# An attention and two gated products: order of the weight preparation, of the loads and of the early stores around the end of the attention

### What does this kernel compute?

```python
q, k, v: (4, 8, 576, 64)                       # float32
# attention: sum of a pooled one (means of 4 rows) and a local one (|i - j| < 4)
out_d = softmax(scale * mean4(q) @ mean4(k).T) @ mean4(v);  out_up = repeat(out_d, 4)
out_local = softmax(where(|i - j| < 4, scale * q @ k.T, -1e9)) @ v
x = heads_to_columns(out_up + out_local)       # (2304, 512)
h = x @ w_in                                   # w_in (512, 2048)
x = (h - tanh(h)) @ w_out                      # w_out (2048, 512)
y = (sigmoid(x @ w_gate) * (x @ w_val)) @ w_out2   # w_gate, w_val (512, 1536)
```

### What was edited?

The second weight tile's raw load moves from unit 2 to unit 12 and the third's from behind the attention to unit 14. To free its slot, the `prob` tiles move to the room of the middle weights and products, and `prob_tr` to that of the second `c_sum`. The second tile's sums, high and low part move from units 6 to 8 behind the attention, and the third tile's high part on ScalarE from before the rest of the first quad to its end. The store of the second tile is no longer cut into early quarters but issued whole in the loop of the quads. q and k are loaded three units ahead instead of two. In each unit GpSimd does the sums of v before the denominators.

```diff
@@ -163,11 +163,12 @@
                 return t
         low, high = Room(MID + MID_BYTES, CSUM), Room(CSUM + 2 * GS + 2 * 4 * T, limit - base)
-        third = Room(RING + 2 * WIN_BYTES, RING + 3 * WIN_BYTES)
+        sums = Room(CSUM + GS, CSUM + 2 * GS)
         COLS = 2 * SLOTS + 4
         PROBS = 2 * SLOTS * KW
         qk = [high.tile(f"qk{i}", [P, 2, S]) for i in range(3)]
-        prob = [third.tile(f"prob{i}", [P, PROBS + 4]) for i in range(3)]
+        prob = []
         qk_down = high.tile("qk_down", [P, 2, SD])
         x_down = high.tile("x_down", [P, SD])
         band = high.tile("band", [P, 140], BF16)
@@ -179,15 +180,17 @@
         prob_tl = [low.tile(f"prob_tl{i}", [KW, 2, TURNED * P]) for i in range(2)]
         REST = HALF + 2 * SD
-        prob_tr = [third.tile(f"prob_tr{i}", [HALF, 2, REST]) for i in range(2)]
+        prob_tr = [sums.tile(f"prob_tr{i}", [HALF, 2, REST]) for i in range(2)]
         ident = low.tile("ident", [P, P])
         ident_b = low.tile("ident_b", [P, P], BF16)
-        zeros_b = low.tile("zeros_b", [P, 512], BF16)
+        zeros_b = high.tile("zeros_b", [P, 512], BF16)
         row_max = low.tile("row_max", [P, COLS])
         neg_max = low.tile("neg_max", [P, 4])
         row_sum = low.tile("row_sum", [P, COLS])
         row_den = low.tile("row_den", [P, COLS])
         row_inv = low.tile("row_inv", [P, COLS])
+        for i in range(3):
+            prob.append(low.tile(f"prob{i}", [P, PROBS + 4]))
         two_banks = [ctx.enter_context(nc.psum_tensor(f"banks{i}", [P, 1024], F32)) for i in range(4)]
         bank = [two_banks[i // 2][:, i % 2 * 512:i % 2 * 512 + 512] for i in range(8)]
@@ -381,14 +384,14 @@
             def kept_in_ready(n):
-                if n < 2:
-                    sp.wait_ge(s_early, 16 * 12)
+                if n < 1:
+                    sp.wait_ge(s_early, 16 * 8)
                 else:
-                    sp.wait_ge(s_kept[n % 3], 16 * len(range(n % 3 + (3 if n % 3 < 2 else 0), n + 1, 3)))
+                    sp.wait_ge(s_kept[n % 3], 16 * len(range(n % 3 + (3 if n % 3 < 1 else 0), n + 1, 3)))
             def kept_mid_ready(n):
                 if n < 1:
-                    sp.wait_ge(s_early, 16 * 12)
+                    sp.wait_ge(s_early, 16 * 8)
                 else:
                     sp.wait_ge(s_keptm[n % 3], 16 * len(range(n % 3 + (3 if n % 3 < 1 else 0), n + 1, 3)))
@@ -482,8 +485,8 @@
             load_qk(1)
             load_qk(2)
             for u in range(UNITS):
-                if 3 <= u + 2 < UNITS:
-                    load_qk(u + 2)
+                if u + 3 < UNITS:
+                    load_qk(u + 3)
                 load_v(u)
                 if u + 1 < UNITS:
                     load_v_four(u + 1)
@@ -491,24 +494,23 @@
                     load_raw(0)
                 if u == 1:
                     load_raw_mid(0)
-                if u == 2:
+                if 6 <= u < 10:
+                    keep_early(kept_in[0], flat_f32(win[0][:, :, :, :, :]), s_wlo, 1, u - 6)
+                if 10 <= u < 12:
+                    keep_early(kept_mid[0], flat_f32(mid[0][:, :, :, :]), s_mlo, 1, 2 * (u - 10))
+                    keep_early(kept_mid[0], flat_f32(mid[0][:, :, :, :]), s_mlo, 1, 2 * (u - 10) + 1)
+                if u == 12:
                     load_raw(1)
-                if 5 <= u < 9:
-                    keep_early(kept_in[0], flat_f32(win[0][:, :, :, :, :]), s_wlo, 1, u - 5)
-                if 9 <= u < 13:
-                    keep_early(kept_in[1], flat_f32(win[1][:, :, :, :, :]), s_wlo, 2, u - 9)
-                if 13 <= u < 15:
-                    keep_early(kept_mid[0], flat_f32(mid[0][:, :, :, :]), s_mlo, 1, 2 * (u - 13))
-                    keep_early(kept_mid[0], flat_f32(mid[0][:, :, :, :]), s_mlo, 1, 2 * (u - 13) + 1)
+                if u == 14:
+                    load_raw(2)
             sp.wait_ge(s_x, UNITS)
-            load_raw(2)
             for n in range(N1):
                 if 3 <= n + 2 < Q1:
                     load_raw(n + 2)
                 elif Q1 <= n + 2 < N1:
                     load_win(n + 2)
-                if 2 <= n + 1 < Q1:
+                if 1 <= n + 1 < Q1:
                     keep_win(n + 1)
                 if 1 <= n < Q1:
                     keep_mid(n)
@@ -603,7 +605,7 @@
                 pool.wait_ge(s_b, BLOCKS * (n - 2))
                 for old in ([n - 3] if n - 3 < Q1 else []) + [kept]:
                     if old < 1:
-                        pool.wait_ge(s_early, 16 * 12)
+                        pool.wait_ge(s_early, 16 * 8)
                     else:
                         pool.wait_ge(s_keptm[old % 3], 16 * len(range(old % 3 + (3 if old % 3 < 1 else 0), old + 1, 3)))
                 pool.dma_start(flat_f32(mid[n % 3][:, :, :, :]), kept_mid[kept]).then_inc(s_mid[n % 3], 16)
@@ -643,8 +645,8 @@
             for t in range(UNITS + 1):
                 if t > 0:
+                    value_sums(t - 1)
                     denominators(t - 1)
-                    value_sums(t - 1)
                     normalise(t - 1)
                 if t == 2:
                     weight_sums(0)
@@ -652,14 +654,12 @@
                     weight_low(0)
                 if t == 5:
                     plain_low(0)
-                if t == 6:
-                    weight_sums(1)
-                if t == 8:
-                    weight_low(1)
                 if t == 10:
                     x_sums(0)
                 if t == 13:
                     x_last_sum(0)
+            weight_sums(1)
+            weight_low(1)
             weight_sums(2)
             weight_low(2)
             for n in range(N1):
@@ -1125,6 +1125,8 @@
                     x_high(s, 5)
                 tanh(n, C21)
                 tanh(n, C12)
+                if n == 0:
+                    weight_high(2)
                 if n + 1 < Q1:
                     plain_high(n + 1)
                 if n == N1 - 1:
@@ -1145,8 +1147,6 @@
                 if t == 3:
                     weight_high(0)
                     plain_high(0)
-                if t == 7:
-                    weight_high(1)
                 if t == 11:
                     x_high(0, 1)
                     x_high(0, 7)
@@ -1166,7 +1166,7 @@
                     copy_local(t - 1, 1)
                 if t == UNITS:
                     copy_c(0, C22)
-            weight_high(2)
+                    weight_high(1)
             first_quad(0, skip=2)
             for n in range(1, N1):
                 first_quad(n)
```

### What does the profiler show before the change?

How to read it: one execution, slowest core, us unless ns; L and a number is a source line. 1 busy time by engine, 2 the same in 40 slices (tenths; PEclk the granted TensorE clock), 3 DMA queues, 4 the chain that set the end, 5 groups by cost and what they waited for, 6 DMA issues and landing times.

```text
span 956.8 us, 15644 instructions
## 1 busy us (share of the span) xinstructions
PE 907.6 (95%) x6056; PEld 847.9 (89%) x6056; DVE 577.3 (60%) x901; ACT 387.9 (41%) x750; POOL 297.8 (31%) x251
## 2 busy tenths in 40 slices
PE   7887876999999999999999999999999999999997
PEld 5666666998999999999999889999999999999996
DVE  7776733757686666856567655656544455544445
ACT  4775644445442333433235444444322234222221
POOL 5998636766111100103004555851300001000000
PEclk7887787999999999999999999999999999999999
DMA  7777625665764545454432466679775555575411
GB/s 205 213 216 203 192 63 199 248 247 218 296 233 156 209 165 198 165 198 173 192 105 70 178 264 263 270 282 369 279 286 213 217 216 216 214 284 210 199 45 67
DMA packets 46521, 197.01 MB, mean 206 GB/s; under 512 B 3984, under 2 KB 15600, under 8 KB 33776
## 3 DMA queue, kind: packets, MB, share of 16 engines
q1 hardware_dynamic: 42416, 166.66, 48.2%
q0 software_dynamic: 4032, 29.36, 8.0%
HBM read 139.90 MB, written 56.10 MB: 205 GB/s over the span
## 4 chain that ended last, share of the span: by engine, by line
PE 81%; POOL 5%; DVE 5%; ACT 3%; issue 3%; DMA 2%; SPq 0%; ACTq 0%; DVEq 0%; POOLq 0%
PE banks L787 42%; PE banks L855 18%; PE banks L971 16%; PE banks L765 1%; DMA qk<-in_k_dram 1%; ACT prob_d L1013 1%; DMA win_raw<-in_moe_w_in_dram 1%; POOL win L593 1%; PE banks L742 1%; PE banks L778 1%; ACT win L1035 1%; DVE x_op L1300 1%; POOL v_four L552 1%; DVE row_sum L1279 1%; PE banks L731 1%
## 5 line engine op out<-in xcount | busy, mean ns | idle before, releaser
L787 PE MATMUL banks<-x_op,pair 128*128 128x384 f32 x1512 | 278.5, 336 | 1.8 <-DVE cg_sum L1462 1.8
L787 PEld LDWEIGHTS banks<-x_op,pair 128*128 128x128 f32 x1512 | 266.7, 189 | 9.7 <-DVE cg_sum L1462 2.1
L855 PE MATMUL banks<-g_parts,mid 128*128 128x384 f32 x1152 | 228.4, 337 | 6.8 <-DVE x_all L1384 5.3
L787 PE MATMUL banks<-x_op,win 128*128 128x384 f32 x1008 | 203.7, 338 | 11.9 <-ACT c_sum L1071 11.9
L855 PEld LDWEIGHTS banks<-g_parts,mid 128*128 128x128 f32 x1152 | 203.1, 189 | 9.7 <-DVE x_all L1384 7.3
L787 PEld LDWEIGHTS banks<-x_op,win 128*128 128x128 f32 x1008 | 179.4, 190 | 12.8 <-issue 11.0
L971 PE MATMUL banks<-wout,p_parts 128*128 128x512 f32 x648 | 163.5, 393 | 1.7 <-issue 1.7
L1384 DVE TENSOR_TENSOR x_all<-banks,x_all 128x384 f32<-128x384 f32 x168 | 93.0, 556 | 83.4 <-PE banks L855 82.9
L971 PEld LDWEIGHTS banks<-wout,p_parts 128*128 128x128 f32 x648 | 120.2, 188 | 22.6 <-issue 2.1
L1487 DVE TENSOR_TENSOR x_all<-banks,x_all 128x512 f32<-128x512 f32 x90 | 62.1, 690 | 113.3 <-PE banks L971 113.3
L615 POOL DMA_DIRECT2D wout<-kept_out x12 | 6.4, 537 | 211.4 <-PE banks L971 211.4
(11 more groups left out here) (93 smaller groups left out, 1023.0 us busy)
## 6 DMA issues: line engine op xcount, KB each, us to landing
pair<-kept_pair SPq DMA_DIRECT2D x24, 1792.0 KB, 10.8
win<-kept_in SPq DMA_DIRECT2D x16, 1792.0 KB, 7.3
kept_pair<-pair SPq DMA_DIRECT2D x12, 1792.0 KB, 11.9
mid<-kept_mid POOLq DMA_DIRECT2D x16, 1024.0 KB, 5.1
wout<-kept_out POOLq DMA_DIRECT2D x12, 1024.0 KB, 11.8
kept_in<-win SPq DMA_DIRECT2D x6, 1792.0 KB, 8.1
kept_mid<-mid SPq DMA_DIRECT2D x7, 1024.0 KB, 7.1
kept_out<-wout SPq DMA_DIRECT2D x6, 1024.0 KB, 14.5
```

Source lines behind the costliest of these rows:

```text
L787: mm = pe.matmul(bk[:, 0:T], weights[:, w, p - 1, kk, :], x_op[:, p - 1, x, kk, :], start=(first and kk == 0 and a == 0), stop=(last and k ...
L855: mm = pe.matmul(bk[:, 0:T], w[:, wp, f, m * P:(m + 1) * P], g[:, gp, 2 * f + t, :], start=(f == 0 and a == 0), stop=(f == 1 and a == 2))
```

### How fast was the old version?

| | |
|---|---|
| time, median of 3 runs | 958.87 us (955.46 to 960.46) |
| profiled execution's own time | 958.83 us |
| its span | 956.8 us |
| TensorE busy | 907.6 us, 95% |
| VectorE busy | 577.3 us, 60% |
| ScalarE busy | 387.9 us, 41% |
| GpSimd busy | 297.8 us, 31% |
| TensorE busy, 0 to 15 / 15 to 60 / 60 to 200 us | 10.43 of 15 / 39.70 of 45 / 112.70 of 140 us |
| TensorE's granted clock there | 0.75 / 0.82 / 0.85 |
| GpSimd busy, 15 to 60 us | 41.53 of 45 us |

### What happened to the run time?

Run time went down by 0.61%.

The changed kernel takes 953.56 us (median of 20 runs, 950.55 to 957.57) against 959.97 us (20 runs, 955.46 to 961.67): the ratio is 0.9939, 95% interval 0.9928 to 0.9951. That is about 5.9 us faster. The profiled spans, 956.8 and 951.3 us, differ by 5.5 us.

What follows compares the result with a forecast made beforehand. It took TensorE to be held behind the attention by the third weights' load, sums and high part, and full behind quad 1: 958.9 - 10.4 + 3 - 8 = about 943.5 us, 80% range 933 to 955.

Steps and rivals of the forecast that it cites:

- 8 us in the attention: In the attention: second tile's low part, earlier q and k, and value sums first, overlapping, gain 8 us together.
- The wait: In quad 0, TensorE's 10.4 us wait for a ScalarE copy behind the third tile's high part goes: about 10.4 us gained.
- What comes back: Before quad 1's copies: two high parts, and the second middle weights' load queued behind a 1.8 MB store; 3 us lost.
- The second tile out of the attention: In the attention, the second tile's low part leaves the chain, 3.97 us; its sums and low part move behind the attention.
- q and k earlier: In the attention, earlier q and k loads remove most of the 5.7 us that TensorE waits for them.
- Value sums ahead of the denominators: In the attention on GpSimd, a 1.27 us addition no longer stands between the denominators and the scaling.
- strongest way to the other side: Quad 1: late GpSimd low part, ScalarE blocked by middle load, 10.4 us wait returns; denominators 2 us late; about 966 us.

Runs made afterwards that it cites:

- a later kernel: Changed kernel with middle load before store, fourth, third and second middle high parts later, value sums first only to the eleventh unit: 950.9 us, ratio 0.9903.

### Why was the prediction right in direction and wrong in size?

The forecast was 943.5 us, 15.4 us less than before: 10.4 us for one wait of TensorE in the first quad (quad 0; a quad is one set of seven products, and the quads follow the attention), less 3 us for what would come back in quad 1, and 8 us in the attention. The change brought 5.9 us. The traces, which differ by 5.5 us, show where the sum failed. Behind the attention TensorE lost 15.8 us to waits and lower clock before and 9.9 us after: 5.9 us gained, 7.4 forecast. The attention ended at 141.0 us instead of 140.6 us: nothing gained, 8 us forecast.

So the change helped for the reason that was named, the stall of TensorE behind the attention, and the forecast missed mainly by its 8 us for the attention. Of the three parts of that term one held (the second tile, 4.1 us), one was worth nothing (q and k), and one was a loss of 2 to 4 us (the order on GpSimd). The second step that failed is the 3 us for what comes back: it was 7.5 us. That the stretch behind the attention still came within 1.5 us of its forecast is partly luck, because 3.9 us of gain that the sum did not have made up for most of this: the lower clock behind the old wait (1.6 us) and three waits for bank release (2.3 us) went as well.

- The wait. The high part of the third weight tile stood on ScalarE ahead of a copy that TensorE needed in quad 0; put behind the quad, it was to free "about 10.4 us". That was right where it was looked for: the 10.39 us wait of TensorE inside quad 0 became one of 0.86 us.
- What comes back. The step named both causes, two high parts ahead of quad 1's copies and the load of middle weights behind a 1.8 MB store, and put them at 3 us. The wait ahead of quad 1 grew from 1.50 to 6.35 us, and the 18 matmuls behind it took 6.09 us instead of 3.41 us: 7.5 us in place of 3. The two high parts alone take 1.69 and 1.06 us, about the whole estimate, and one of them stood there before. What it had no room for is ScalarE's wait for the load (2.81 us; the load took 7.72 us) and the lower clock behind the wait (2.7 us). With the load issued ahead of the store it landed in 4.2 us and the wait was 3.43 us.
- Two waits in a row. Moving that load forward changed nothing by itself (ratio 0.993 to before, against 0.9939 with the change), for ScalarE then waited 6.12 us for GpSimd's sums of the fourth tile, in front of the tanh of quad 1, and TensorE 3.60 us for what came behind. With the fourth tile's high part put behind the tanh as well, the kernel took 949.5 us (ratio 0.9901). The chain of waits names one cause at a time.
- The early load was needed. With the high part's move alone, all loads as before, the kernel took 956.8 us, 3.4 us less than before. TensorE then waited 6.02 us in quad 1, where ScalarE was held by the third tile's load and sums.
- The second tile out of the attention. Forecast as 3.97 us off the chain; put back inside, it made the changed kernel 4.1 us slower, and the attention ended at 144.8 us. This step was right. GpSimd does that work now in a time in which it waited 12.9 us for a load before.
- q and k earlier. Forecast as most of 5.7 us; alone it brought nothing (ratio 1.0003, 0.9987 to 1.0018). TensorE's waits for k fell to 1.6 us and its waits for GpSimd's scaled probabilities rose from 8.5 to 18.0 us. A wait in the list of waits is not a term of the sum unless what ends next is also earlier.
- Value sums ahead of the denominators. Forecast as a gain, by the 1.27 us addition that no longer lies between denominators and scaling; alone it made the kernel 4.1 us slower, and taken out of the changed kernel it gave 2.0 us back. The sum counted only the way behind the denominators; that they come later was named as a risk and given no term. The 2 us of additions and a wait for the load of v (8.6 us in the changed kernel's trace) now lie ahead of them, and ScalarE may not overwrite the row sums before the denominators are read: it waited 7.1 us for this (0.3 us before), 4.5 us of it behind the sums of x. And GpSimd now idles while VectorE inverts, 16.9 us (3.3 us before), which the value sums used to fill.

The prediction's "strongest way to the other side" had both of these mechanisms, ScalarE blocked behind the middle load and denominators 2 us late; both came, far smaller than the 966 us that it gave for them.

The single parts give 4.1 us for the second tile, nothing for q and k and 2 us lost to the order in the changed kernel. That would be an attention 2 us shorter; in the traces it ended 0.4 us later. Intervals of 1 us and a spread of 2 us between traces of the same attention can hide the difference. The tiles that changed their room and the stores that moved in the attention were never run by themselves.

In its trace the changed attention led by 6.6 us when its twelfth unit began, and by 3.5 us at the next. The part of the loss that is measured: the denominators behind the sums of x were 2.2 us later because the value sums stood between. How much of the rest is VectorE's longer subtractions beside GpSimd, how much TensorE's lower clock there (granted 0.76 in this step, 0.88 before), and how much the spread between executions, was not taken apart.

### What carries over to other kernels?

When an instruction is moved out of a wait in an in-order queue, list what will stand ahead of the next instruction that the critical engine needs, on every queue, with its own duration: here the next two blockers, a load behind a store and a high part ahead of the tanh, were worth 3.6 us together and nothing when only the first of them was removed. Issue a small load that is needed soon ahead of a large store that is needed late. Price a wait of a critical engine only after looking at what the same engine waits for next. When two pieces of an auxiliary engine's work are swapped, look at both sides: who waits for the one that is now later. And before shorter waits and moved work inside a pipelined stage are added up as gains, ask what would move the stage's end: here gains of 8 us were counted, and the end stayed where it was.

### What did the runs show of the hardware?

- A load's place behind a store on the same queue. The 0.5 MB load of middle weights took 7.72 us from issue to landing behind the 1.8 MB store, and 4.2 us ahead of it; behind another 0.5 MB load, in the kernel with the high part's move alone, it took 4.5 us. The Trainium skill's page "DMA: Bandwidth & Descriptors", section "Queues, rings and completion order", says that descriptors of one issuing engine's row are consumed in ring order on each DMA engine; the three durations agree with that.
- A short wait of TensorE can cost more than itself. In the changed kernel the profile grants it 0.50 of its clock, the 1.2 GHz level, right behind the 6.35 us wait:

```profile
153.30:156.30 3.00, 2.98 (x9) 0.50 0.95 397
156.30:159.30 3.00, 3.00 (x11) 0.51 1.04 410
```

  (stretch, length, PE busy, granted clock, DMA share, GB/s). 18 matmuls took 6.09 us there. With the load moved ahead of the store, behind 3.43 us of waiting, the same 18 took 3.39 us, at a granted clock of 1.00; with the fourth tile's high part late as well, behind the same 3.43 us, they took 4.98 us at 0.66 on average; and in a later kernel, behind only 2.15 us, 4.87 us. So the length of the wait alone does not tell which clock follows. The Trainium skill's page "TensorE: Matmul & The Clock Gate", Part 1, describes a gate with two levels, 1.2 and 2.4 GHz, that follows how busy TensorE has been. The rows agree with the two levels and with a fall behind a wait.
- VectorE and GpSimd hold each other up. VectorE's subtraction of two 128x768 tiles took 0.94 us with GpSimd idle, 2.06 us beside GpSimd's value sums, and 2.83 us beside its scaling and its sums of x; a GpSimd sum of x that takes 1.80 us elsewhere took 2.40 us there. The ends of these instructions say how: in the kernel with the sums of x in two parts GpSimd's ended at 87.19 and 89.66 us, VectorE's at 88.00 and 90.47 us, 0.81 us behind each time. In the traces of all sixteen kernels, between 60 and 165 us, 75 such subtractions began while GpSimd was in an instruction, and every one ended 0.80 to 0.83 us behind the end of a GpSimd instruction, whatever its own length (0.96 to 2.83 us). That is what one would see if the subtraction did its work, 0.94 us alone, only once GpSimd's instruction was over; so the price of such a meeting is what is left of the other engine's instruction. The Trainium skill's page "GPSIMD Engine Reference", section "Specifications", says that GpSimd shares its SBUF interfaces with VectorE and that VectorE instructions with two SBUF inputs contend; this case agrees, with up to three times the duration. It means that moving GpSimd's work beside VectorE's is not free even where both have time.
